# Reordering the opening of a fused attention, MLP and routed-expert kernel, with fewer filler matmuls

### Which function is being tuned?

```python
# q, k, v: (4, 8, 576, 64); n_tokens = 4 * 576 = 2304, d_model = 512
scores = (1.0 / np.sqrt(D)) * np.matmul(q, k.transpose(0, 1, 3, 2))
mask = (rel >= 0) & (rel < 64)
scores = np.where(mask, scores, -1000000000.0)
attn = np.exp(scores - np.max(scores, axis=-1, keepdims=True))
attn = attn / (np.sum(attn, axis=-1, keepdims=True) + 1e-09)
x = np.matmul(attn, v)                     # reshaped to (2304, 512)

h = x @ w_in                               # w_in (512, 2048)
sp = np.where(h > 20.0, h, np.log1p(np.exp(np.minimum(h, 20.0))))
x = (h * np.tanh(sp)) @ w_out              # w_out (2048, 512)

do_compute = (x @ w_skip) > 0
e_idx = np.argmax(x[do_compute] @ w_gate, axis=1)   # 8 experts
gate_w = softmax(x[do_compute] @ w_gate)[e_idx]
y = gate_w * (np.maximum(x @ w1[e], 0.0) @ w2[e])   # w1 (512, 1024), w2 (1024, 512)
out = x + y                                # for the rows of do_compute, x for the others
```

### Which lines change?

It touches only the opening. TensorE runs 28 filler matmuls instead of 36 before the first scores. The lists of TensorE, ScalarE and VectorE for the first two chunks' attention, the slice splitting and ticks 0 to 6 are permuted, and for ticks 4 and 5 `down_hi` and `down_lo` stand together. The loads of attention groups 6 and 7 stand before weight slices 7 and 14, and 9, 11, 13 and 15. The work itself is unchanged apart from the eight fillers.

```diff
--- before.py
+++ after.py
@@ -291,7 +291,7 @@
 
         HI_POOL = (0, 2, 4, 6, 8)
         HI_ACT = (10, 12, 14, 9, 11, 13, 15, 1, 3, 5, 7)
-        LO_DVE = (0, 2, 4, 6, 8, 12, 14, 10, 11, 13, 9, 15, 1, 3, 5, 7)
+        LO_DVE = (0, 2, 4, 6, 8, 12, 14, 10, 9, 11, 13, 15, 1, 3, 5, 7)
         RAW = 4
         OPENING = 6
         QUAD = 2 * NB + 1
@@ -433,12 +433,12 @@
             load_group(5, 1)
             for s in (8, 3, 10, 5, 12):
                 load_slice(s)
+            load_group(6, 0)
             for s in (7, 14):
                 load_slice(s)
-            load_group(6, 0)
+            load_group(7, 1)
             for s in (9, 11, 13, 15):
                 load_slice(s)
-            load_group(7, 1)
             sp.dma_start(wrt[:, :, :], w_rt.rearrange("(d p) n -> p d n", p=P)).then_inc(wrt_in, 16)
 
             def store_y(c):
@@ -803,7 +803,7 @@
                     last.then_inc(bz_ok, 1)
 
             pe.wait_ge(ones_ok, 1)
-            keep_warm(36)
+            keep_warm(28)
             scores_first(0)
             scores_first(1)
             scores_first(2)
@@ -818,37 +818,35 @@
             keep_warm(4)
             weigh_v_first(1)
             probs_T_first(3)
-            scores(1, 0)
             weigh_v_first(2)
             weigh_v_first(3)
+            scores(1, 0)
             up(0)
             up(1)
             probs_T(1, 0)
-            up(2)
             weigh_v(1, 0)
             scores(1, 1)
+            up(2)
             down_raw(0)
+            probs_T(1, 1)
             up(3)
-            probs_T(1, 1)
+            scores(1, 2)
             down_raw(1)
             weigh_v(1, 1)
-            scores(1, 2)
             up(4)
-            down_raw(2)
             probs_T(1, 2)
             up(5)
             weigh_v(1, 2)
-            up(6)
+            down_raw(2)
             scores(1, 3)
             down_raw(3)
+            up(6)
+            probs_T(1, 3)
             up(7)
-            probs_T(1, 3)
-            down_hi(4)
             scores(2, 0)
+            down(4)
             weigh_v(1, 3)
-            down_lo(4)
-            down_hi(5)
-            down_lo(5)
+            down(5)
             for J in range(OPENING, NC * NJ):
                 tick(J)
             rows_T(1, 0, 1)
@@ -1047,8 +1045,8 @@
             exp_first(2)
             probs_T_out_first(0)
             exp_first(3)
+            probs_T_out_first(1)
             x_hi_out_first(0)
-            probs_T_out_first(1)
             probs_T_out_first(2)
             x_hi_out_first(1)
             probs_T_out_first(3)
@@ -1060,31 +1058,31 @@
             probs_T_out(1, 0)
             mish_exp(1)
             round_slice(10)
+            x_hi_out(1, 0)
             mish_recip(1)
-            x_hi_out(1, 0)
             round_slice(12)
             att_exp(1, 1)
             mish_exp(2)
             round_slice(14)
+            probs_T_out(1, 1)
+            mish_recip(2)
+            mish_exp(3)
+            att_exp(1, 2)
+            x_hi_out(1, 1)
+            mish_recip(3)
+            mish_exp(4)
+            probs_T_out(1, 2)
             round_slice(9)
-            mish_recip(2)
             round_slice(11)
-            mish_exp(3)
+            mish_exp(5)
+            mish_recip(4)
             round_slice(13)
-            probs_T_out(1, 1)
-            mish_recip(3)
-            x_hi_out(1, 1)
             round_slice(15)
-            att_exp(1, 2)
-            mish_exp(4)
-            mish_recip(4)
-            probs_T_out(1, 2)
-            mish_exp(5)
             x_hi_out(1, 2)
+            att_exp(1, 3)
+            mish_recip(5)
+            g_hi_out(4)
             mish_exp(6)
-            mish_recip(5)
-            att_exp(1, 3)
-            g_hi_out(4)
             probs_T_out(1, 3)
             mish_recip(6)
             g_hi_out(5)
@@ -1447,61 +1445,61 @@
             normalise_first(1)
             soften_first(3)
             normalise_first(2)
+            rest_of_slice(0)
             normalise_first(3)
-            rest_of_slice(0)
             x_lo_out_first(0)
             x_lo_out_first(1)
+            x_lo_out_first(2)
+            rest_of_slice(2)
+            x_lo_out_first(3)
             soften(1, 0)
-            x_lo_out_first(2)
-            x_lo_out_first(3)
-            rest_of_slice(2)
-            normalise(1, 0)
             rest_of_slice(4)
             dve.wait_ge(consts, 2)
             mish_n(0)
+            normalise(1, 0)
             rest_of_slice(6)
+            rest_of_slice(8)
             mish_a(0)
             mish_n(1)
+            soften(1, 1)
             mish_b(0)
+            x_lo_out(1, 0)
             mish_c(0)
-            soften(1, 1)
-            rest_of_slice(8)
             mish_a(1)
+            rest_of_slice(12)
             normalise(1, 1)
             mish_b(1)
             mish_n(2)
-            x_lo_out(1, 0)
             mish_c(1)
-            rest_of_slice(12)
             rest_of_slice(14)
-            mish_n(3)
             mish_a(2)
             rest_of_slice(10)
             soften(1, 2)
             mish_b(2)
+            mish_n(3)
+            mish_c(2)
             x_lo_out(1, 1)
-            mish_c(2)
             normalise(1, 2)
+            mish_a(3)
             mish_n(4)
+            mish_b(3)
+            rest_of_slice(9)
             rest_of_slice(11)
+            mish_c(3)
             rest_of_slice(13)
-            mish_a(3)
-            mish_b(3)
-            mish_c(3)
+            x_lo_out(1, 2)
+            soften(1, 3)
             mish_a(4)
+            mish_n(5)
             mish_b(4)
-            x_lo_out(1, 2)
-            mish_n(5)
-            rest_of_slice(9)
-            soften(1, 3)
+            normalise(1, 3)
             mish_c(4)
             mish_a(5)
+            mish_n(6)
             mish_b(5)
-            normalise(1, 3)
-            mish_n(6)
             rest_of_slice(15)
+            soften(2, 0)
             mish_c(5)
-            soften(2, 0)
             x_lo_out(1, 3)
             for J in range(OPENING, NC * NJ):
                 tick(J)
```

### What does the profiler show before the change?

The page is one execution under the profiler, slowest core; times in us unless marked ns, Lnnn a source line. Parts: engine busy times, 40 slices in busy tenths (PEclk is TensorE's granted clock), DMA queues, the critical chain, the costliest instruction groups (busy, mean ns, idle before and its releaser), DMA issues.

```text
span 692.1 us, 14256 instructions
## 1 busy us (share of the span) xinstructions
PE 672.4 (97%) x5242; PEld 591.1 (85%) x5242; DVE 490.0 (71%) x968; ACT 358.2 (52%) x784; POOL 252.8 (37%) x230
## 2 busy tenths in 40 slices
PE   7999999999999999999999999999999999999994
PEld 7768888888888888888888888888888988998894
DVE  5988777866876877785886686688688654464361
ACT  5674665565565565555556556544453343533530
POOL 3313334443444352444252434245552422121221
PEclk9999999999999999999999999999999999999998
DMA  9941221171183141234124115001657899999940
GB/s 278 311 148 39 77 71 39 43 134 39 39 151 87 40 99 40 78 22 117 40 63 114 39 42 135 1 23 41 243 183 257 259 398 393 334 340 355 352 153 3
DMA packets 62885, 97.21 MB, mean 140 GB/s; under 512 B 23062, under 2 KB 27158, under 8 KB 62816
## 3 DMA queue, kind: packets, MB, share of 16 engines
q1 hardware_dynamic: 59200, 91.01, 43.3%
q0 software_dynamic: 3168, 4.51, 2.0%
q10 hardware_dynamic: 448, 0.79, 0.4%
HBM read 84.97 MB, written 13.73 MB: 143 GB/s over the span
## 4 chain that ended last, share of the span: by engine, by line
PE 81%; DVE 7%; DMA 6%; issue 3%; ACT 2%; SPq 0%; POOLq 0%; POOL 0%; DVEq 0%; ACTq 0%
PE Y L677 25%; PE H L649 17%; PE PTB L649 9%; PE OB L799 8%; PE H L781 8%; PE OB L633 3%; DMA w<-moe_w 2%; PE SB_ L612 2%; PE MB L721 2%; PE SB_ L620 2%; DMA out_rows<-ot,blk_tok 2%; DMA xs<-y_rows,blk_tok 1%; DVE w_lo L1379 1%; PE Y L691 1%; PE MB L709 1%
## 5 line engine op out<-in xcount | busy, mean ns | idle before, releaser
L1644 POOL TENSOR_TENSOR q_sb<-n_sb,r_sb 128x512 f32<-128x512 f32 x72 | 93.5, 1299 | 273.8 <-ACT r_sb L947 150.8
L677 PE MATMUL Y<-wout_hi,g_hi 128*128 128x512 f32 x272 | 111.2, 409 | 2.9 <-ACT g_hi L953 2.7
L649 PE MATMUL H<-x_hi,win_hi 128*128 128x256 f32 x384 | 111.7, 291 | 1.1 <-DVE x_lo L1155 1.1
L649 PE MATMUL H<-x_lo,win_hi 128*128 128x256 f32 x384 | 107.9, 281 | 0.0
L649 PE MATMUL H<-x_hi,win_lo 128*128 128x256 f32 x384 | 107.9, 281 | 0.0
L677 PE MATMUL Y<-wout_lo,g_hi 128*128 128x512 f32 x272 | 107.6, 396 | 0.0
L1650 POOL TENSOR_TENSOR g_lo<-g_sb,g_hi 128x512 fp32r<-128x512 f32 x68 | 88.0, 1295 | 1.9 <-DVE a_sb L1224 1.4
L781 PEld LDWEIGHTS H<-xT,w 128*128 128x128 f32 x768 | 87.6, 192 | 1.0
L781 PE MATMUL H<-xT,w 128*128 128x128 f32 x768 | 88.0, 276 | 0.0
L649 PEld LDWEIGHTS H<-x_hi,win_hi 128*128 128x128 f32 x384 | 72.3, 188 | 5.7 <-issue 3.6
L677 PE MATMUL Y<-wout_hi,g_lo 128*128 128x512 f32 x272 | 75.7, 400 | 0.0
(11 more groups left out here) (212 smaller groups left out, 1417.4 us busy)
## 6 DMA issues: line engine op xcount, KB each, us to landing
w<-moe_w SPq DMA_DIRECT2D x23, 2048.0 KB, 10.9
kT<-k_T SPq DMA_DIRECT2D x32, 256.0 KB, 3.2
vw<-v_w SPq DMA_DIRECT2D x32, 256.0 KB, 3.3
y_rows<-ytile SPq DMA_DIRECT2D x36, 128.2 KB, 6.1
out_rows<-ytile SPq DMA_DIRECT2D x36, 128.0 KB, 5.4
win<-moe_w_in SPq DMA_DIRECT2D x8, 512.0 KB, 9.1
qbd<-q_T SPq DMA_DIRECT2D x64, 64.0 KB, 2.6
wout<-moe_w_out SPq DMA_DIRECT2D x8, 512.0 KB, 8.5
```

The costliest lines, as they stand in the source:

```text
L649: last = nc.tensor.matmul(HM3[J % 3][:, f, :], wt[:, j, d, f * P:(f + 1) * P], xt[:, c % 2, d, :], start=(n == 0), stop=(n == 3 * DB - 1))
L677: last = nc.tensor.matmul(Y[t][:, :], gt[:, J % 2, lo:lo + P], wt[:, 2 * j + f, :], start=(j == 0 and f == 0 and wt is wout_hi and gt is g ...
L1644: nc.gpsimd.tensor_tensor(q_sb[:, :], n_sb[:, J % 2, :], r_sb[:, J % 2, :], ALU.mult).then_inc(q_ok, 1)
```

### How long did it take before?

| | before |
|---|---|
| time, median of 3 runs | 693.69 us (693.3 to 694.9) |
| time of the profiled execution | 693.69 us |
| its span in the profile | 692.1 us |
| TensorE (PE) busy | 672.4 us, 97% |
| VectorE (DVE) busy | 490.0 us, 71% |
| ScalarE (ACT) busy | 358.2 us, 52% |
| GpSimd (POOL) busy | 252.8 us, 37% |
| chain that ended last, by engine | PE 81%, DVE 7%, DMA 6%, issue 3%, ACT 2% |
| TensorE's granted clock, in each of the 13 stretches read | 1.00 |

### Faster or slower?

Slower: a run takes 0.59% more time than it did.

The changed kernel took 697.78 us (median of 6 runs, 696.15 to 699.59), the kernel before beside it 693.70 us (6 runs). The ratio is 1.0059, with a 95% interval of 1.0039 to 1.0081: slower by about 4 us.

A forecast was written before the change was run, and what follows sets the result against it. TensorE, busy 97% of the span, was taken to bound the kernel. Gains of about 1.7 us against a 1.3 us later down-projection, partly recovered, and 0.3 us left 0.5 us gain: 693.2 us, range 690.8 to 695.8 us.

The forecast's parts named there:

- the delay of the first down-projection: Opening, tick 0: the first down-projection starts about 1.3 us later; later ticks take some of that back.
- the late weight loads: Load queue: slices 7 and 14 stand behind group 6's wait, 9 to 15 behind the next; possible time about 696.5 us.
- the new start: Before the first up-projection: shorter path to the last x_lo, despite a split ahead of it; counted as 0.2 us gain.
- That TensorE bounds the kernel and that a loss in the opening passes to the end: Whole kernel: TensorE busy 97% of the span; what the first 80 us save or lose should pass to the end.
- The fillers: Before the first scores: eight fewer give at most 0.9 us, less if scores wait for data; counted as 0.4 us.
- The weight split placed ahead of the last x_lo: VectorE before the first up-projection: a split of 1.22 us now stands before the last x_lo.
- The pT wait of 1.1 us near 41 us: TensorE's wait for pT, 1.1 us, should go, since ScalarE rounds the late slices after that copy.
- g_raw of tick 0: VectorE: one more split (1.22 us), softening (about 1.4 us) and x_lo (0.4 us) ahead; about 1.2 us idle absorbs part.
- The second normalisation: VectorE in the opening: standing behind mish_n, it may add 0.3 us.
- The load queue: Strongest way to the slow side: ScalarE stalling on a late slice for one up-projection, 2.83 us, gives about 696.5 us.

### Why was the prediction wrong?

The prediction forecast 693.2 us, a gain of 0.5 us, and the kernel took 697.78 us against 693.70 us. Two steps failed above all: the delay of the first down-projection, put at 1.3 us, was 2.8 us even where the clock held, and the late weight loads, left out of the sum, cost 1.8 us. The main cause of the loss: the new orders behind the first up-projection and the new load order make TensorE, which bounds the kernel, wait in the opening. In an execution of the changed kernel (with 36 fillers) whose TensorE clock never fell there, TensorE reached the same point of its work, the scores issued in tick 7, at 82.93 us instead of 79.30 us; that is 3.6 us of waits net of what the change gains. Half of it, 1.8 us, lies in the stretch for which the weight slices come late, and it went when the load order alone was put back (10.44 us for that stretch's work, against 12.28 us). The other half comes from VectorE's and ScalarE's results: the next chunk's probabilities `pr`, their transposed copy `pT`, and `g_raw`, the hidden values of tick 0 that the first down-projection needs.

Changing the kernel before in steps, each with its ratio to it (steps have an uncertainty of about 0.2 to 0.3%, some 1.5 to 2 us, each, so the traces must carry the split too):

| kernel | ratio, 95% interval | step, of 693.5 us |
|---|---|---|
| before, 28 fillers | 0.9987 (0.9975 to 0.9999) | -0.9 us |
| and the new start | 1.0005 (0.9989 to 1.0021) | +1.2 us |
| and the new orders behind it | 1.0034 (1.0015 to 1.0052) | +2.0 us |
| and the new load order: the whole change | 1.0059 (1.0039 to 1.0081) | +1.7 us |

The third step holds lost clock besides waits: the mean clock of that kernel's twelve executions was 0.9927, against 0.9956 for the kernel before. An estimate from executions that kept their clock in the opening: from the first up-projection to the scores issued in tick 7, the changed kernel with 36 fillers took 63.99 us; less the 1.8 us of the late slices that is 62.2 us, against 60.7 us in the kernel before with the new start. So the new orders behind the start cost about 1.5 us in waits.

Point by point:

- That TensorE bounds the kernel and that a loss in the opening passes to the end was right: at the scores issued in tick 7 the profiled execution was 4.8 us behind, and its span ended 5.2 us later.
- The fillers were put at a gain of 0.4 us. Alone they gave 0.13%, 0.9 us (0.1 to 1.7 us by the interval), and in the profiled executions 0.4 us at the scores issued in tick 7 (78.91 against 79.30 us). The term was right as far as this resolves.
- The new start was put at a gain of 0.2 us. It lost: put on top of the 28 fillers it moved the first up-projection from 18.38 to 19.48 us. The weight split placed ahead of the last x_lo (VectorE's second part of the attention output) was priced at 1.22 us; in the profile it took 1.97 us, beside two GpSimd casts that took 1.04 and 1.30 us. This price is a matter of timing: in the execution with 36 fillers the split began 0.08 us before the cast, took 1.22 us, and the two casts took 3.02 us. The Trainium skill, in SBUF — State Buffer, section "Who interferes with whom", says that a VectorE instruction with two SBUF inputs contends with a GpSimd instruction that reads SBUF. By that rule this split and these casts, which overlap, are in each other's way, and the traces agree; which of them paid went by which had begun first.
- The pT wait of 1.1 us near 41 us was to go. It went, but the same reordering took the third up-projection, up(2), from between transposing the next chunk's first probabilities and weighing its values, and 0.7 us for ScalarE's copy appeared there. Only the removed wait was counted.
- g_raw of tick 0 was to come 1.3 us later, with some given back. It came 4.3 us later in the profile (34.34 against 30.07 us), 2.8 us later in the execution with the clock intact (32.88 us). What was missing besides is that, by the traces, VectorE's instructions take longer beside GpSimd's. The second normalisation, moved behind the Mish step mish_n, was priced at 0.3 us, and where it ran undisturbed the two up-projections' stretch was 0.3 us longer (6.07 against 5.78 us, loads and start put back); in the execution with the clock intact it took 1.42 us instead of 0.69 us beside a cast, and the stretch was 1.0 us longer. And two splits in a row took 3.43 us, not twice 1.22 us, around GpSimd's product. Of the terms in the sum this is the one most under-sized. It is also not VectorE's list behind the start alone: with the new start alone TensorE already waited 1.9 us for g_raw of tick 0, against 0.7 us with the 28 fillers alone, and with VectorE's list and the loads as before the g_raw wait was gone and 2.7 us for pT had come in its place (ratio 1.0022 against 1.0034 with the loads alone, not apart by the intervals). The loss sits in how TensorE's, ScalarE's and VectorE's new orders meet; which pair carries it was not separated.
- The load queue was named as the strongest way to the slow side, with a whole up-projection's length, 2.83 us, for its price, and stood at nothing in the sum. The mechanism was right: the weight slices behind attention group 7 were issued at 49.40 us instead of 31.62 us, ScalarE stood 3.2 us for one, and of that 1.84 us reached TensorE (12.28 us against 10.44 us for the same work with the load order put back). What failed was to treat it as a rival instead of a term: the trace of before already showed the condition, the next groups' issues waiting for TensorE (group 7's at 43.07 us). The 1.84 us goes with VectorE's list: with its early part put back and the loads as changed, the same work took 11.10 us, 0.7 us more.
- The clock was not considered. It was 0.50 from about 19.9 to 23.3 us in the profiled execution, behind 1.28 us in which TensorE stood for the last x_lo, and the two up-projections took 7.61 us instead of 5.78 us. It does not happen in every execution: of seven, the four with a mean clock of 0.997 took 696.2 to 697.9 us and the three with 0.991 to 0.994 took 698.9 to 699.6 us, so some 2 us in three of seven. The kernel before has such executions as well (of 23, four had a mean of 0.994, and took 695.3 to 696.9 us). So the clock widens the spread and adds somewhat to the median; it is not the main cause, since the four with 0.997 already stand 2.4 us or more above the median before. The fillers do not seem to decide it: with eight more, three of six executions of the changed kernel had means of 0.992 to 0.994, and eight fewer left the kernel before at the same mean. A mean does not say where the clock was lost, and profiled executions that kept 1.00 through the opening had 0.994 to 0.997.
- The Trainium skill, in TensorE: Matmul & The Clock Gate, section "Part 1: The HAM clock gate", says that the monitor behind the clock runs freely and does not restart with a kernel, so that the same kernel meets the change of clock at other places in other runs. By that rule the same lists can meet the fall at different places, and the traces agree: with the same lists up to the first up-projection, the clock fell at 19.9 us in the changed kernel, at 15 us with the loads put back, and not at all in the opening with the loads and VectorE's early list put back.

### What carries over to other kernels?

In a hand-written schedule, price a move by the wait it opens as well as by the one it closes: list for every cross-engine hand-over what now stands between its two ends. A load that stands behind a wait on the bounding engine's progress inherits every delay of that engine; keep loads that need no such wait ahead of it. Filler matmuls ahead of real work are worth removing only as far as the data is there, and the gain has to be checked alone: here the one gaining part (0.9 us by the times, 0.4 us by the traces) was hidden in a change that lost 4.1 us.

### What the hardware did that was not expected

- When a split on VectorE and a cast on GpSimd, both reading SBUF, overlapped, the one that had begun first kept about its full speed and the other paid. In seven profiled executions with the same start, the split of slice 2 took 1.97 to 2.02 us in the three in which GpSimd's cast had begun 0.10 to 0.15 us ahead of it, and 1.21 to 1.27 us in the other four. With 36 fillers the split began 0.08 us ahead, took 1.22 us, and the two casts took 3.02 us instead of 1.04 us each. Two splits in a row took 3.43 us around a GpSimd product, and 4.60 us around a cast and a product with the loads and the start put back.
- A TensorE wait can cost twice: with the loads and the start put back, 3.1 us of idle time was followed by some 7 us at a granted clock of 0.50, and the stretch of work was 4.1 us longer than in the kernel before with 28 fillers. It need not: with the loads and VectorE's early list put back, a wait of 2.7 us was followed by work at 1.00.
- It happens outside the opening too: in the kernel before with the new start alone, TensorE waited 1.9 us near 572 us, its clock was 0.50 from about 574 to 578 us, and the part of the span behind the opening was 1.6 us longer than in the kernel before.
